# Attention, a routed MoE and an FFN on one core: a third PSUM bank for the down results, gating in fewer points, GpSimd pieces regrouped

### What is the reference?

```python
# attention: q, k, v are 4 x 8 x 576 x 64; causal, window of 128 keys, linear bias
scores = q @ k.T / 8 - slope[h] * |i - j|, masked to 0 <= i - j < 128
attn = exp(scores - max); attn /= sum(attn) + 1e-9; x = attn @ v      # 2304 x 512

# MoE: 8 experts, w1 is 512 x 1024, w2 is 1024 x 512 each
logits = x @ w_gate; P = exp(logits - logits.max())
for _ in range(8):
    P /= P.sum(1, keepdims=True) + 1e-9
    P /= P.sum(0, keepdims=True) + 1e-9
    P *= N / E
out = sum over e of P[:, e:e+1] * (np.maximum(x @ w1[e], 0) @ w2[e])

# FFN: 512 -> 2048 -> 512
h = out @ w_in; result = np.maximum(0.01 * h, h) @ w_out
```

### Which lines change?

`b_y` gets bank 2, which was free after the gating logits, as a third bank, and `down` and `result` take banks in turns of three. A tile now waits for the one three before it. The logits are copied out of bank 2 already at the end of unit 0. Gating takes three steps a unit and starts in unit 1; units 7 and 9, and the one behind each start of a token group, are no longer spread. The turning of the first MoE result into the FFN's layout (`turn_x2`) stands before the sum of the second product, and after the last tile. At a start, GpSimd makes the low part of S4 before the next unit's weight sums, not after. The scaling of `acc` by ScalarE moves into unit 7. In attention, GpSimd casts an operand in one piece of 768 columns instead of two of 384, and a point has one piece instead of two; what doesn't fit is done behind the last point.

```diff
--- before.py
+++ after.py
@@ -129,7 +129,7 @@
         bank56 = ctx.enter_context(nc.psum_tensor("bank56", [P, 1024], fp32))
         bank += [bank56[:, 0:512], bank56[:, 512:1024], ctx.enter_context(nc.psum_tensor("bank7", [P, 512], fp32))]
         b_s, b_tail, b_p, b_o = (bank[0:2], bank[3:5]), bank[2], bank[5:7], bank[7]
-        b_a, b_b, b_c, b_y, b_m = (bank[0], bank[1]), bank[7], (bank[3], bank[4]), (bank[5], bank[6]), bank[2]
+        b_a, b_b, b_c, b_y, b_m = (bank[0], bank[1]), bank[7], (bank[3], bank[4]), (bank[5], bank[6], bank[2]), bank[2]
         LT = 2 * TAIL
         QUADS = [slice(q, q + P // 4) for q in range(0, P, P // 4)]
 
@@ -264,7 +264,7 @@
         def spread(k):
 
 
-            return isinstance(k, int) and (k <= SETTLED or any(s - 1 <= k <= s + 1 for s in STARTS))
+            return isinstance(k, int) and (k < 2 * PER_EXPERT - 1 or k == 2 * PER_EXPERT or k in STARTS or k + 1 in STARTS)
 
         def logits_at(tile):
 
@@ -532,11 +532,10 @@
                 def half_sum(to, a, b, op, k):
                     g.tensor_tensor(to[:, k, :], a[:, k, :], b[:, k, :], op).then_inc(x0_sum, 1)
 
-                def half_cast(op, of, k):
-                    g.tensor_copy(operand(x_hi, 0, op)[:, k, :], of[:, k, :]).then_inc(x0_cast, 1)
+                def cast(op, of):
+                    g.tensor_copy(operand(x_hi, 0, op), of).then_inc(x0_cast, 1)
 
                 def half_low(op, of, k):
-                    pool.wait_ge(x0_cast, 2 * op + k + 1)
                     g.tensor_tensor(operand(x_lo, 0, op)[:, k, :], of[:, k, :], operand(x_hi, 0, op)[:, k, :],
                                     ALU.subtract).then_inc(x0_low, 1)
 
@@ -549,40 +548,34 @@
                     at((9, 10)[k], (2, 0)[k])
                     pool.wait_ge(x0_sum, 1 + k)
                     half_sum(s2, s1, a11, ALU.subtract, k)
-                    half_cast(A11, a11, k)
                 for k in range(2):
                     at(10, 1 + k)
                     pool.wait_ge(x0_sum, 3 + k)
                     half_sum(s4, a12, s2, ALU.subtract, k)
-                    half_cast(S1, s1, k)
+                at(11, 0)
+                cast(A11, a11)
                 for k in range(2):
-                    at(11, k)
-                    half_low(A11, a11, k)
-                    half_cast(A12, a12, k)
-                for k in range(2):
-                    at((11, 12)[k], (2, 0)[k])
-                    half_low(S1, s1, k)
-                    half_cast(S2, s2, k)
-                for k in range(2):
-                    at(12, 1 + k)
+                    at(11, 1 + k)
                     half_sum(s3, a11, a21, ALU.subtract, k)
-                    pool.wait_ge(x0_sum, 5 + k)
-                    half_cast(S4, s4, k)
-                for k in range(2):
-                    at(13, k)
-                    half_low(A12, a12, k)
-                    pool.wait_ge(x0_sum, 7 + k)
-                    half_cast(S3, s3, k)
-                for k in range(2):
-                    at((13, 14)[k], (2, 0)[k])
-                    half_low(S2, s2, k)
-                    half_cast(A22, a22, k)
-                for k in range(2):
-                    at(14, 1 + k)
-                    half_low(S4, s4, k)
-                for k in range(2):
-                    at(15, k)
-                    half_low(S3, s3, k)
+                for n, (op, of, then, of_then) in enumerate(((S1, s1, A11, a11), (A12, a12, S1, s1), (S2, s2, A12, a12))):
+                    at(12 + n, 0)
+                    cast(op, of)
+                    pool.wait_ge(x0_cast, n + 1)
+                    for k in range(2):
+                        at(12 + n, 1 + k)
+                        half_low(then, of_then, k)
+                at(15, 0)
+                pool.wait_ge(x0_sum, 6)
+                cast(S4, s4)
+                at(15, 1)
+                pool.wait_ge(x0_sum, 8)
+                cast(S3, s3)
+                at(15, 2)
+                cast(A22, a22)
+                for n, (op, of) in enumerate(((S2, s2), (S4, s4), (S3, s3))):
+                    pool.wait_ge(x0_cast, 4 + n)
+                    for k in range(2):
+                        half_low(op, of, k)
 
             first_operands()
 
@@ -622,10 +615,10 @@
                     low_x(phase_of(n), 1)
                 if n > 2:
                     low_down(n - 1, (n - 1) % 2)
+                if n in STARTS:
+                    low_x(phase_of(n), 2)
                 if n + 1 < END:
                     sum_up(n + 1)
-                if n in STARTS:
-                    low_x(phase_of(n), 2)
                 early = 8 if after <= PASSES else 4
                 if start - early <= n < start - early + 4:
                     take_sum(after, n - start + early)
@@ -759,6 +752,14 @@
             def relu(f, half, s, of):
                 a.activation(hs_hi[s][:, hidden_part(f, half)], of[:, 0:NU], ACT.Relu).then_inc(hi_done, 1)
 
+            def scale_first(tiles):
+
+                act.wait_ge(sk_step, 11 * ROUNDS)
+                act.wait_ge(y_free, TILES * PER_EXPERT)
+                for tile in tiles:
+                    part = acc[0][:, tile * D:(tile + 1) * D]
+                    a.activation(part, part, ACT.Copy, scale=gate[:, tile * E:tile * E + 1]).then_inc(scaled, 1)
+
             def unit(k, s):
 
                 early_copies(k, s)
@@ -772,11 +773,18 @@
                 copy_lt(k, 1)
                 cast_up_sums(k, s)
                 cast_down(k, s)
+                if isinstance(k, int) and k == 1:
+                    act.wait_ge(neg_done, 1)
+                    a.activation(gate[:, :], gate[:, :], ACT.Exp, bias=neg_gmax[:, 0:1]).then_inc(gate_exp, 1)
+                if isinstance(k, int) and k == 2 * PER_EXPERT - 1:
+                    scale_first(range(HALF_TILES))
                 act.wait_ge(c22_done, k + 1)
                 relu(1, 1, s, b_c[1 - s])
                 act.wait_ge(c12_done, k + 1)
                 relu(1, 0, s, b_c[s])
                 casts(k, 3)
+                if isinstance(k, int) and k == 2 * PER_EXPERT - 1:
+                    scale_first(range(HALF_TILES, TILES))
                 act.wait_ge(a_done, 4 * k + 4)
                 relu(0, 1, s, b_a[s])
                 casts(k, 4)
@@ -814,14 +822,6 @@
                 high(0, 1, b_a[s])
                 casts(k, 4)
 
-            def scale_first(tiles):
-
-                act.wait_ge(sk_step, 11 * ROUNDS)
-                act.wait_ge(y_free, TILES * PER_EXPERT)
-                for tile in tiles:
-                    part = acc[0][:, tile * D:(tile + 1) * D]
-                    a.activation(part, part, ACT.Copy, scale=gate[:, tile * E:tile * E + 1]).then_inc(scaled, 1)
-
             def settled(first, ends):
                 with act.Fori(first // 2, ends // 2) as j:
                     for s in range(2):
@@ -829,13 +829,6 @@
 
             for k in range(SETTLED + 1):
                 unit(k, k % 2)
-                if k == 1:
-                    act.wait_ge(neg_done, 1)
-                    a.activation(gate[:, :], gate[:, :], ACT.Exp, bias=neg_gmax[:, 0:1]).then_inc(gate_exp, 1)
-                if k == 6:
-                    scale_first(range(HALF_TILES))
-                if k == 7:
-                    scale_first(range(HALF_TILES, TILES))
             settled(SETTLED + 1, STARTS[1] - 2)
             for p in range(1, PASSES):
                 for k in range(STARTS[p] - 2, STARTS[p] + 2):
@@ -926,7 +919,7 @@
 
             def result(n, tile, phase, how, e):
 
-                y = b_y[tile % 2]
+                y = b_y[tile % 3]
                 dve.wait_ge(y_done, TILES * n + tile + 1)
                 to = acc[phase % 2][:, tile * D:(tile + 1) * D]
                 if tile == 0 and how in ("first", "first share"):
@@ -1004,7 +997,7 @@
 
                 if not isinstance(k, int):
                     return
-                if k == 1 and point == 0:
+                if k == 0 and point == 3:
                     dve.wait_ge(lg_done, 1)
                     split = 16 * E
                     d.memset(col_part[:, :], 0.0).then_inc(col_clear, 1)
@@ -1012,7 +1005,6 @@
                     d.tensor_copy(gate[:, split:], b_m[:, 7 * TAIL:7 * TAIL + NT * E - split]).then_inc(gate_in, 1)
                     dve.wait_ge(gate_in, 2)
                     d.reduce_max(lmax[:, :], gate[:, :], AX.X).then_inc(max_step, 1)
-                if k == 1 and point == 3:
                     dve.wait_ge(max_step, 1)
                     for quad in QUADS:
                         last = d.transpose(col_turned[QUADS[0], quad], lmax[quad, :].to_broadcast([P // 4, P // 4]))
@@ -1023,8 +1015,12 @@
                     for quad in QUADS:
                         last = d.tensor_scalar(neg_gmax[quad, :], gmax[QUADS[0], :], -1.0, None, ALU.mult)
                     last.then_inc(neg_done, 1)
-                step = 4 * (k - 2) + point - 2
-                if 0 <= step <= 2 * ROUNDS:
+                step = None
```

(26 more changed lines are left out.)

### What does the profiler show before the change?

One profiled execution on the slowest core, in us unless ns is written; L12 is line 12 of the kernel. 1 busy time (PEld: TensorE's weight loads), 2 busy tenths in 40 slices (PEclk: granted clock), 3 DMA queues, 4 the chain that ended last, 5 costly groups with the idle time before them and its releaser, 6 DMA issues.

```text
span 2004.9 us, 33255 instructions
## 1 busy us (share of the span) xinstructions
PE 1988.4 (99%) x10896; PEld 1771.1 (88%) x10896; DVE 1188.3 (59%) x2441; ACT 883.4 (44%) x1703; POOL 1385.2 (69%) x1889
## 2 busy tenths in 40 slices
PE   8999999999999999999999999999999999999999
PEld 6788888999898998999889888899889988889888
DVE  9968755555556555555555655555555566666665
ACT  8953443334334333334333443334333455545553
POOL 5536677667867667666786867666777777877863
PEclk9999999999999999999999999999999999999999
DMA  5411221212122421212221242212221134132221
GB/s 184 130 57 64 67 71 64 72 63 73 63 74 76 114 73 63 73 63 71 66 71 65 79 121 63 73 63 65 71 67 69 63 85 115 64 106 64 78 90 53
DMA packets 91411, 155.75 MB, mean 78 GB/s; under 512 B 45632, under 2 KB 54336, under 8 KB 91328
## 3 DMA queue, kind: packets, MB, share of 16 engines
q1 hardware_dynamic: 91328, 154.71, 24.5%
HBM read 145.24 MB, written 9.44 MB: 77 GB/s over the span
## 4 chain that ended last, share of the span: by engine, by line
PE 92%; DVE 4%; ACT 1%; POOL 1%; issue 1%; ACTq 0%; DVEq 0%; POOLq 0%
PE bank L1443 16%; PE bank L1445 16%; PE bank L1444 16%; PE bank L1361 14%; PE bank L1364 14%; PE bank L1363 14%; DVE sc L882 1%; DVE sc L867 1%; ACT sc L645 1%; PE bank L1318 0%; DVE esum_eps L876 0%; PE bank L1288 0%; POOL up_lo L473 0%; POOL down_lo L481 0%; DVE einv L878 0%
## 5 line engine op out<-in xcount | busy, mean ns | idle before, releaser
L473 POOL TENSOR_TENSOR up_lo<-stage_up,up_hi 128x256 fp32r<-128x256 f32 x826 | 590.5, 747 | 515.8 <-ACT up_hi L720 326.8
L1361 PE MATMUL bank<-x_hi,up_hi 128*128 128x384 f32 x1680 | 563.6, 335 | 2.0 <-POOL x_lo L593 1.7
L1445 PE MATMUL bank<-down_hi,hs_lo 128*128 128x512 f32 x1440 | 565.2, 392 | 0.0
L1444 PE MATMUL bank<-down_lo,hs_hi 128*128 128x512 f32 x1440 | 564.4, 392 | 0.0
L1443 PE MATMUL bank<-down_hi,hs_hi 128*128 128x512 f32 x1440 | 562.7, 391 | 1.5 <-issue 0.8
L1364 PE MATMUL bank<-x_hi,up_lo 128*128 128x384 f32 x1680 | 563.1, 335 | 0.0
L1363 PE MATMUL bank<-x_lo,up_hi 128*128 128x384 f32 x1680 | 562.5, 335 | 0.0
L760 ACT ACTIVATE hs_hi<-bank 128x384 fp32r<-128x384 f32 x384 | 186.1, 492 | 774.1 <-PE bank L1364 641.5
L957 DVE SCALAR_TENSOR_TENSOR acc<-bank,gate,acc 128x512 f32<-128x512 f32 x516 | 387.0, 750 | 231.2 <-PE bank L1445 219.2
L481 POOL TENSOR_TENSOR down_lo<-stage_down,down_hi 128x256 fp32r<-128x256 f32 x472 | 335.6, 750 | 12.4 <-ACT down_hi L735 12.4
L1443 PEld LDWEIGHTS bank<-down_hi,hs_hi 128*128 128x128 f32 x1440 | 270.2, 188 | 66.6 <-DVE acc L946 4.8
(11 more groups left out here) (117 smaller groups left out, 1689.6 us busy)
## 6 DMA issues: line engine op xcount, KB each, us to landing
stage_up<-w_up SPq DMA_DIRECT2D x120, 512.0 KB, 3.5
stage_down<-w_down SPq DMA_DIRECT2D x120, 512.0 KB, 3.4
qk<-qk SPq DMA_DIRECT2D x15, 576.0 KB, 3.7
v_nat<-v SPq DMA_DIRECT2D x16, 320.0 KB, 2.9
x_mem<-x_turned SPq DMA_DIRECT2D x72, 64.0 KB, 2.2
x_raw<-x_mem SPq DMA_DIRECT2D x16, 256.0 KB, 3.9
result<-acc SPq DMA_DIRECT2D x16, 256.0 KB, 4.5
x_raw<-x_mem SPq DMA_DIRECT2D x4, 128.0 KB, 3.5
```

The source lines that it names most:

```text
L473: last = g.tensor_tensor(up_lo[s][:, part], raw(op), up_hi[s][:, part], ALU.subtract)
L1361: m.matmul(to[:, 0:NU], up_hi[s][:, w], x_hi[:, x], start=first and c == 0, stop=False, skip_group_check=True)
L1444: m.matmul(to[:, :], hs_hi[s][:, h], down_lo[s][:, w], start=False, stop=False)
L1445: last = m.matmul(to[:, :], hs_lo[s][:, h], down_hi[s][:, w], start=False, stop=f == 1)
```

### How long did it take before?

| what | value |
|---|---|
| time, median of 3 | 2006.82 us (2005.97 to 2007.16) |
| profiled execution: time / span | 2006.76 us / 2004.9 us |
| TensorE busy (matmul) / weight load | 1988.4 us, 99% / 1771.1 us, 88% |
| VectorE / ScalarE / GpSimd busy | 59% / 44% / 69% |
| granted TensorE clock | 1.0 of full speed |
| chain that ended last | PE 92%, DVE 4%, ACT 1%, POOL 1%, issue 1% |
| TensorE idle, of that in the first 200 us | 16.6 us, 10.0 us |

### What was predicted before the run?

Behind attention TensorE was taken to set the pace, in attention VectorE, over 90% busy and on the chain. 2006.8 - 1.5 - 1.5 - 2.5 + 0.5 = 2001.8 us; predicted 2002.0 us, range 1998.5 to 2006.5 us.

### What happened to the run time?

Faster: a run takes 0.5% less time than it did.

| kernel | median | range, runs |
|---|---|---|
| before | 2006.51 us | 2005.97 to 2007.16, 5 |
| changed | 1996.79 us | 1996.57 to 1997.46, 5 |

The ratio is 0.995, with a 95% interval of 0.9939 to 0.9961: 9.7 us faster, where 4.8 had been forecast, and outside the range of 1998.5 to 2006.5 us.

What follows compares the result with a forecast made beforehand.

Steps and rivals of the forecast that it cites:

- the third bank: Down tiles' weight loads wait 4.8 us in 20 places for VectorE to clear a bank; a third bank wins 1.5 us.
- The step that failed: Down tiles: listed waits of 4.8 us, partly hidden by overlapping matmul records; not all need be lost, so 1.5 us taken off.
- A wrong floor: Units behind attention: a weight load takes 188 ns, longer than 384 columns can take, so products run at the loads' pace.
- GpSimd's low part of the operand S4: Units: waited for in two places, 1.7 us; made before the weight sums, about 3 us of work, it wins 1.5 us.
- GpSimd's pieces in attention: Attention: one piece a point, about 2 us instead of 3, wins 0.4 us a step over some six steps, 2.5 us.
- One of its signs: Attention: GpSimd's cast at 103.92 us was said to run into VectorE's normalising.
- the six low parts pushed behind the last point: End of attention: 6 us of GpSimd work, said to end before the third product of unit 0 asks for it.
- The 0.5 us booked against the other moves: Fewer spread units, moved turning and scaling shift work of engines 44 to 69% busy; 0.5 us of new waits.
- The loss named as the strongest way to the other side: Five starts: GpSimd, full, delivers the next unit's weights late, 1 to 2 us each time; 2009 us.
- Its other half: End of attention: the low parts of S2, S4 and S3 and the weight sums behind them run late; same 2009 us case.

Runs made afterwards that it cites:

- The paced version: The changed kernel with one wait more: the six half low parts of S2, S4 and S3 wait until the last attention step is normalised; 1992.86 us.

### Why was the prediction wrong?

Direction and places were right, the size was half. The forecast was 2002.0 us; 1996.79 was measured. The third bank carries the miss.

**The main cause: the third bank was booked at 1.5 us, and alone it gives 8.4.** The kernel before with only the third bank took 1998.98 us against 2007.4, and the changed kernel with its third bank taken away took 2006.91 against 2007.55, no gain that can be told. The step that failed took the listed waits of the down tiles' weight loads for VectorE, 4.8 us in 20 places, as the upper bound of what a bank can give. Two things were missing from it.

The first is in the list itself. The rows were read from 1560 us on, and there VectorE is named. Over the whole run the kernel before has one more row for the same loads of a size to matter, with no engine named. Its seven places are units 4 to 6, in which VectorE does the gating, and four MoE units in which it turns the first result into the FFN's layout:

```profile
PEld bank L1443 <- issue: 3.0, 7, 0.6
```

With the third bank alone this row is gone too, so these were waits for a bank as well. A turning, 0.70 us of VectorE between two tiles, made gaps of 0.49 to 0.79 us from load to load, where 0.227 is the rule; the six units with a turning lost 2.1 us.

The second is in no list. In every settled unit (one whose six down tiles stand in a row) two loads came late, by 0.04 to 0.05 us in the mean. That is too little for the list and hidden in the busy time, because the modelled matmul (0.39 us) reaches over its successor (0.23 us later). About half of it was regained by the next load, and the rest made 15.55 us a unit, against 15.51 with three banks. The reason is the turn-around of a bank: 1.94 us from a tile's first load to VectorE's start, 0.75 us of VectorE, and 0.05 us to the next load, 2.74 us; two tiles of twelve loads at 0.227 us take 2.72. With VectorE's operation cut to 0.62 us (it added 384 of 512 columns) two banks gave the same 15.507 us a unit as three.

Together the bank alone won 3.5 us in the units without start or turning behind unit 10, 2.1 us in those with a turning, 1.3 us in the first ten, and 0.5 us each at the starts and in the last unit.

**A wrong floor.** The prediction said that the products of 384 columns run at the pace of the weight loads, 188 ns. Their loads start every 173 ns and overlap. A check was at hand: 42 matmuls of products at 188 ns and 36 of tiles at 227 ns make 16.1 us, more than the 15.55 us that a unit took. At 173 ns they make 15.4 us, so there was room below 15.55; with three banks a settled unit took 15.51. The floor went into no term of the sum, and that it kept this room from being looked for is argued, not shown.

**GpSimd's low part of the operand S4, made before the next unit's weight sums: booked at 1.5 us, and the parts don't add.** It was waited for at all five starts of a token group, not at two: gaps of 0.7 us at three of them and 1.43 us at two (the waits list had 1.7 us in all, again for the part that the modelled matmuls don't cover). With this order alone the kernel took 2006.38 us against 2007.4, no clear gain: at three of the five starts a gap of 1.12 to 1.45 us stood before the sixth tile of the same unit, whose load waited for its bank. With the bank as well it took 1995.58, 3.4 us below the bank alone. A wait that one part removes became another's, and the sum of single effects missed it.

**GpSimd's pieces in attention: booked at 2.5 us won, 1.7 lost.** The idea was that with one piece a point GpSimd keeps out of VectorE's way. It was right in the steps where the pieces are spread: the first product of unit 0, which stands in the last attention step, comes 1.97 us earlier. One of its signs was misread: the cast at 103.92 us ran beside the start of VectorE's normalising and did not slow it (four pieces in 1.14 us, as without GpSimd). The prediction then checked the six low parts pushed behind the last point only against the product that reads them, and that held. It did not check them against VectorE's last normalise, which ran beside them: 3.85 us in place of 1.14, TensorE idle for 2.36 us, its clock granted at 0.66 in the window from 120 to 125 us. With one wait that keeps them behind the last normalise the changed kernel took 1992.86 us; with the old attention it took 1995.13.

**The 0.5 us booked against the other moves** (gating in fewer points, fewer spread units, the moved turning and scaling) was about right in that they do next to nothing: the third bank, the S4 order and the attention pieces with that wait alone took 1992.99 us, and with the other moves 1992.86. The turning's new place is worth 2 us only where there are two banks (2004.41 us against 2007.01).

The loss named as the strongest way to the other side, late weights at every start, did not occur: in the changed kernel no start has a gap of over 0.24 us between loads. Its other half, trouble at the end of attention, did, by another mechanism.

### What carries over to other kernels?

Compute a buffer's turn-around (first write, reader's start, reader's time, release) against the producer's time for the other buffers: where the two are equal, as 2.74 and 2.72 us here, a third buffer can pay in every round, and the list of waits need not show it. Measure by the starts of weight loads per unit, since the busy time of TensorE swallows gaps of less than a modelled overlap. Read the list of waits for the whole run, and rows without a named engine too. When work is moved off a path, look at what runs beside its new place. With two parts that free the same engine, time them together, as one alone may only move the wait.

### What did the runs show of the hardware?

- GpSimd and VectorE took turns, a whole instruction each. In the changed kernel's last step GpSimd's pieces end at 117.15, 118.17, 119.17 and 120.17 us, and VectorE's four normalising pieces, 0.35 us each when alone, end at 117.30, 118.33, 119.32 and 120.32 us: one got through per GpSimd piece. It goes the other way too: beside VectorE's two-input subtraction of 0.95 us a GpSimd piece of 1.0 us took 1.64 us. The Trainium skill, "SBUF — State Buffer", section "Who interferes with whom", has GpSimd and VectorE share a pair of ports: where VectorE works in one of its two-port modes, whoever issues first keeps the pair for the whole instruction and the other blocks; an instruction of VectorE with two inputs from SBUF contends as well. The trace agrees, 3.85 us for four pieces between pieces of about 1.0 us; which mode VectorE was in it doesn't show.
- Nothing of the kind was seen where VectorE's bias operations (128x256) read PSUM: they took 0.42 us with and without GpSimd beside them.
- A pause of 2.36 us of TensorE was followed by a lower granted clock, 0.66 over the five microseconds from 120 us, and the 16 value products that take 1.09 us in the kernel before took 1.65 us. The paced version, without the pause, kept 1.0; the two-bank version with the same low parts unpaced had 0.66 again.
